# Channel products one tile per token slot, residuals loaded by tile

**Profile.** How to read it: one execution, slowest core, us unless ns; L and a number is a source line. 1 busy time by engine, 2 the same in 40 slices (tenths; PEclk the granted TensorE clock), 3 DMA queues, 4 the chain that set the end, 5 groups by cost and what they waited for, 6 DMA issues and landing times.

```text
span 652.3 us, 15313 instructions
## 1 busy us (share of the span) xinstructions
PE 637.2 (98%) x6254; PEld 611.8 (94%) x6254; DVE 343.9 (53%) x561; ACT 280.4 (43%) x572; POOL 256.2 (39%) x262
## 2 busy tenths in 40 slices
PE   9899999999999999999999999999999999999998
PEld 5778999999999999999999999998899999999997
DVE  7958774255564255564132277559655655463112
ACT  5755544234544234544233464547453544442000
POOL 6757852133323133323111747337534424432110
PEclk9999999999999999999999999999999999999999
DMA  9485212016103006101013415052514143320202
GB/s 320 141 322 196 94 47 85 2 32 234 48 3 129 2 32 234 48 3 38 1 37 105 151 61 169 25 146 49 131 39 123 41 105 73 82 71 19 73 0 73
DMA packets 47444, 58.50 MB, mean 90 GB/s; under 512 B 16784, under 2 KB 40848, under 8 KB 47376
## 3 DMA queue, kind: packets, MB, share of 16 engines
q1 hardware_dynamic: 47376, 57.54, 27.9%
HBM read 44.55 MB, written 9.44 MB: 83 GB/s over the span
## 4 chain that ended last, share of the span: by engine, by line
PE 91%; DVE 4%; issue 1%; ACT 1%; POOL 1%; DMA 1%; DVEq 0%; ACTq 0%
PE banks L782 24%; PE banks L812 23%; PE banks L1229 22%; PE banks L1114 5%; PE banks L1293 4%; PE banks L412 3%; PE banks L473 2%; PE banks L533 2%; PE banks L541 2%; PE banks L1621 1%; PE banks L727 1%; DVE whole L1160 1%; DMA stage<-w 1%; DVE cos_t L1166 1%; DVE tail L361 1%
## 5 line engine op out<-in xcount | busy, mean ns | idle before, releaser
L796 DVE SCALAR_TENSOR_TENSOR hidL<-banks,hidH 128x384 fp32r<-128x384 f32 x96 | 53.3, 555 | 104.5 <-ACT hidH L792 104.3
L782 PE MATMUL banks<-uH,w1H 128*128 128x384 f32 x288 | 100.5, 349 | 0.3 <-POOL w2L L238 0.3
L812 PE MATMUL banks<-hidH,w2H 128*128 128x384 f32 x288 | 96.8, 336 | 1.0 <-DVE u_t L754 0.5
L782 PE MATMUL banks<-uH,w1L 128*128 128x384 f32 x288 | 96.7, 336 | 0.0
L782 PE MATMUL banks<-uL,w1H 128*128 128x384 f32 x288 | 96.7, 336 | 0.0
L812 PE MATMUL banks<-hidH,w2L 128*128 128x384 f32 x288 | 96.6, 335 | 0.0
L812 PE MATMUL banks<-hidL,w2H 128*128 128x384 f32 x288 | 96.3, 334 | 0.0
L792 ACT ACTIVATE hidH<-banks 128x384 fp32r<-128x384 f32 x96 | 47.1, 490 | 77.6 <-PE banks L782 77.6
L398 POOL TENSOR_TENSOR k_end<-qka_sb,tail 112x384 f32<-112x384 f32 x32 | 30.7, 960 | 69.0 <-DVE tail L361 69.0
L782 PEld LDWEIGHTS banks<-uH,w1H 128*128 128x128 f32 x288 | 54.2, 188 | 2.5 <-POOL w2L L238 0.6
L812 PEld LDWEIGHTS banks<-hidH,w2H 128*128 128x128 f32 x288 | 54.1, 188 | 2.4 <-issue 1.7
(11 more groups left out here) (152 smaller groups left out, 1586.0 us busy)
## 6 DMA issues: line engine op xcount, KB each, us to landing
qka_sb<-qka SPq DMA_DIRECT2D x28, 582.5 KB, 6.5
v_sb<-v_nat SPq DMA_DIRECT2D x32, 144.0 KB, 6.0
stage<-w SPq DMA_DIRECT2D x6, 768.0 KB, 5.1
x_dram<-u_t SPq DMA_DIRECT2D x8, 576.0 KB, 3.5
x_f<-x_dram SPq DMA_DIRECT2D x24, 192.0 KB, 2.9
stage<-x_dram SPq DMA_DIRECT2D x8, 576.0 KB, 4.3
out_t<-stage SPq DMA_DIRECT2D x24, 192.0 KB, 1.9
stage<-tok_r_t SPq DMA_DIRECT2D x3, 768.0 KB, 4.4
```

The source lines that it names most:

```text
L782: last = nc.tensor.matmul(ps[:, 0:HALF], w[:, f, P * k:P * (k + 1)], x[half][:, k, :], start=(k == 0 and i == 0), stop=(k == DM_TILES - 1 ...
L796: nc.vector.scalar_tensor_tensor(hidL[s % 2][:], hid_ps[s % 2][:, 0:HALF], 0.0, hidH[s % 2][:].bitcast(F32), ALU.max, ALU.subtract).then_i ...
L812: last = nc.tensor.matmul(acc[m][:, 0:HALF], w[:, f, P * m:P * (m + 1)], x[s % 2][:], start=(f == 0 and i == 0), stop=(f == F_TILES - 1 an ...
```

**Old kernel.**

| What | Value |
|---|---|
| median of 3 runs | 654.39 us |
| time of the profiled execution | 654.03 us |
| span of its trace | 652.3 us |
| TensorE busy | 637.2 us (98%) |
| VectorE busy | 343.9 us (53%) |
| ScalarE busy | 280.4 us (43%) |
| GpSimd busy | 256.2 us (39%) |
| DMA moved | 58.50 MB, mean 90 GB/s |

**Reference program.**

```python
def _moe2_ref(x, w_theta, w_tok_r, w_tok_i, w_ch) -> np.ndarray:
    theta = x @ w_theta
    cos_t, sin_t = (np.cos(theta), np.sin(theta))
    zr = x * cos_t
    zi = x * sin_t
    yr = np.einsum('ts,bsd->btd', w_tok_r, zr)
    yi = np.einsum('ts,bsd->btd', w_tok_i, zi)
    y = yr + yi
    u = x + y
    return (u + np.maximum(u @ w_ch, 0.0)).astype(np.float32)
...
def reference(**kwargs):
...
    attn_out = _attn_ref(**attn_kwargs)
    B, H, S, D = attn_out.shape
    x = np.ascontiguousarray(attn_out.transpose(0, 2, 1, 3)).reshape(B, S, H * D)
    x = _moe_ref(x=x, **moe_kwargs)
    return _moe2_ref(x=x, **moe2_kwargs)
```

**Modification.** A slot takes one channel tile: tiles 0 and 1 of a batch in its slots 4 and 5, tiles 2 to 5 in slots 0 to 3 of the next batch. For the last batch tiles 2 to 5 come after the last token product. The functions take a tile in place of a half, and the residual is loaded by tile, each with its own semaphore (six in place of two).

```diff
-        def load_res(sp, b, half):
+        def load_res(sp, b, t):
+            half, m = divmod(t, DM_TILES)
             if b:
-                sp.wait_ge(S["fin_done"], 2 * DM_TILES * (b - 1) + DM_TILES * (half + 1) + START)
+                sp.wait_ge(S["fin_done"], 2 * DM_TILES * (b - 1) + t + 1 + START)
             else:
                 sp.wait_ge(S["wL_done"], TOK_I + half + 1 - EARLY)
-            sp.dma_start(x_res[half], x2_dram[b, :, :, HALF * half:HALF * (half + 1)]).then_inc(S[f"xr_in{half}"], 16)
+            sp.dma_start(x_res[half][:, m, :], x2_dram[b, :, m, HALF * half:HALF * (half + 1)]
+                         ).then_inc(S[f"xr_in{t}"], 16)
...
         def dve_u2(dve, b, j):
...
-            dve.wait_ge(S[f"xr_in{half}"], 16 * (b + 1))
+            dve.wait_ge(S[f"xr_in{j}"], 16 * (b + 1))
...
-        def pe_channel(pe, b, half):
+        def pe_channel(pe, b, t):
+            half, m = divmod(t, DM_TILES)
+            G = 2 * DM_TILES * b + t
             pe.wait_ge(S["u2L_done"], 2 * DM_TILES * b + DM_TILES * (half + 1))
-            for m in range(DM_TILES):
-                t = DM_TILES * half + m
-                G = 2 * DM_TILES * b + t
-                if G > 1:
-                    pe.wait_ge(S["fin_done"], G - 1 + START)
-                i = 0
-                for k in range(DM_TILES):
...
+            if G > 1:
+                pe.wait_ge(S["fin_done"], G - 1 + START)
+            i = 0
+            for k in range(DM_TILES):
+                for w, x in ((wchH, u2H), (wchH, u2L), (wchL, u2H)):
+                    last = nc.tensor.matmul(ch_ps[t % 2][:, 0:HALF], w[:, k, P * m:P * (m + 1)],
+                                            x[:, k, HALF * half:HALF * (half + 1)],
+                                            start=(i == 0), stop=(i == 3 * DM_TILES - 1))
+                    i += 1
+            last.then_inc(S["c_ready"], 1)
+
+        def dve_final(dve, b, t):
+            half, m = divmod(t, DM_TILES)
+            dve.wait_ge(S["c_ready"], 2 * DM_TILES * b + t + 1 + START)
+            wait(dve, S[f"out_done{t % 2}"], 16 * (DM_TILES * b + t // 2) + START)
...
-        LATE_CHANNEL, EARLY_CHANNEL = 1, 4
+        FIRST_CHANNEL = 4
...
         def channel_at(b, j):
-            if j == LATE_CHANNEL and b:
-                return b - 1, 1
-            if j == EARLY_CHANNEL and b + 1 < BATCH:
-                return b, 0
+            if j >= FIRST_CHANNEL:
+                return b, j - FIRST_CHANNEL
+            if b:
+                return b - 1, j + TOK_TILES - FIRST_CHANNEL
             return None
+
+        LEFT_OVER = range(TOK_TILES - FIRST_CHANNEL, 2 * DM_TILES)
...
-            for half in range(2):
-                pe_channel(pe, BATCH - 1, half)
+            for t in LEFT_OVER:
+                pe_channel(pe, BATCH - 1, t)
...
-            for half in range(2):
-                load_res(sp, 0, half)
+            for t in range(2 * DM_TILES):
+                load_res(sp, 0, t)
             turn_planes(sp, 1, 0)
...
-                        late, half = channel_at(b, j)
-                        store_out(sp, late, half)
-                        load_res(sp, late + 1, half)
+                        of, t = channel_at(b, j)
+                        store_out(sp, of, t)
+                        if of + 1 < BATCH:
+                            load_res(sp, of + 1, t)
```

More of the change, by code:

```diff
@@ L136, in mixer_kernel @@
             h_ready hidH_done hidL_done acc_ready x2_done x2_out0 x2_out1
-xf_in0 xf_in1 xf_in2 xH_done xL_done xr_in0 xr_in1 xt_ready planes_done planes_in0 planes_in1 x_td_done
+xf_in0 xf_in1 xf_in2 xH_done xL_done xr_in0 xr_in1 xr_in2 xr_in3 xr_in4 xr_in5 xt_ready planes_done planes_in0 planes_in1 x_td_done
             th_ready turns_done whole_done r1_done r2_done angle_done sin_done abs_done cos_done zp_done
@@ new lines, in pe_channel, with store_out @@
+            last.then_inc(S["c_ready"], 1)
[3 more added lines that the diff above has]
+            wait(dve, S[f"out_done{t % 2}"], 16 * (DM_TILES * b + t // 2) + START)
+            nc.vector.scalar_tensor_tensor(out_sb[t % 2], ch_ps[t % 2][:, 0:HALF], 0.0, x_res[half][:, m, :],
+                                           ALU.max, ALU.add).then_inc(S["fin_done"], 1)
+        def store_out(sp, b, t):
+            half, m = divmod(t, DM_TILES)
+            sp.wait_ge(S["fin_done"], 2 * DM_TILES * b + t + 1 + START)
+            sp.dma_start(out_t[b, P * m:P * (m + 1), HALF * half:HALF * (half + 1)], out_sb[t % 2]
+                         ).then_inc(S[f"out_done{t % 2}"], 16)
@@ L1374, in token_dve @@
             dve_u2(dve, BATCH - 1, TOK_TILES - 1)
-            for half in range(2):
-                dve_final(dve, BATCH - 1, half)
+            for t in LEFT_OVER:
+                dve_final(dve, BATCH - 1, t)
         def token_pool(pool):
@@ L1400, in token_sp @@
                     if channel_at(b, j):
-                        late, half = channel_at(b, j)
-                        store_out(sp, late, half)
-                        load_res(sp, late + 1, half)
-            for half in range(2):
-                store_out(sp, BATCH - 1, half)
+                        of, t = channel_at(b, j)
+                        store_out(sp, of, t)
+                        if of + 1 < BATCH:
+                            load_res(sp, of + 1, t)
+            for t in LEFT_OVER:
+                store_out(sp, BATCH - 1, t)
         def act_small_hi(act, part):
```

**After the run.** New time over old: 0.9931, so faster.

The kernel after takes 649.82 us (649.32 to 650.07, 4 runs), against 654.37 us before in the same session: a ratio of 0.9931, 95% interval 0.9914 to 0.9948.

A forecast was written before the change was run, and what follows sets the result against it. TensorE was taken to set the pace from slot 3 of batch 0 on. The sum was 654.4 - 3.9 (five waits gone) + 1.0 (wait for u2L at the end) = 651.5 us, range 650.7 to 652.9.

The forecast's parts named there:

- Why VectorE read the bank so late: Slots shared with theta: VectorE reads the first tile's bank only after that slot's angle operations, at 464.44 us; TensorE resumes at 465.04.
- the first term: Channel matmuls from 425 us on: all five TensorE waits for an earlier tile's final VectorE operation go, minus 3.9 us.
- The give-back at the end: Last token tile: only channel tile 2 of half 0 still hides making u2L, so TensorE waits about 1.0 us.
- no new wait would come in the slots: The 20 slots now holding one tile: no new waits expected; the contrary case was 0.3 us each, adding 6.0 us.
- The wait of theta on xL: Slots of batch 0 said to be bounded by VectorE, ahead of the change: the 1.4 us wait stays.

**Why the gain was larger than predicted.**

The forecast was 654.4 - 3.9 + 1.0 = 651.5 us: five waits of TensorE go, and one of about 1.0 us comes at the end. Measured were 649.82 us.

**The main cause of the gain.** In the kernel before, three channel tiles that shared a slot had two PSUM banks between them, so the third waited for VectorE to read the first one's bank, five times in the kernel, 3.9 us of idle time in all. With one tile per slot a bank is free long before it is wanted, and those waits are gone. That the bank is the cause is shown: the old order of three tiles together, given a third bank, took 648.24 us against 654.08. The loads by tile are not the cause: in the old order they alone gave 653.79 us, and without them the new order took 649.87 us, as the whole change did. Why VectorE read the bank so late is only read from the timeline: in its order of work the angle operations of that slot stand first. No run moved them.

**The step that failed is the size of the first term: "all five waits should go: minus 3.9 us".** The mechanism was right, but the sum took the rows of waits for their cost, and what went is worth 5.2 us. A row of waits counts idle time from the end of the matmul before, while in a stream the next matmul begins 0.17 us before that end; and the first matmul after a wait is 0.1 us longer. A wait of this stream so costs its row plus about 0.25 us. Four pairs of traces give it, each as the difference in the length of the stage less the idle rows (3.92 us is the sum of 1.60, 0.56, 0.55, 0.58 and 0.63, and 3.34 and 1.48 us are made of waits of 0.65 and 0.74): (217.69 - 212.48 - 3.92) / 5 = 0.26 us for five waits that a third bank removed, (213.55 - 212.45 - 0.81) = 0.29 us for the wait at the end, (216.98 - 212.48 - 3.34) / 5 = 0.23 us for five that were added at the end, (215.50 - 213.55 - 1.48) / 2 = 0.24 us for two that were added in the new order. So the first term should have been 3.9 + 5 x 0.26 = 5.2 us; the 1.3 us of restarts were left out.

The Trainium skill, in "TensorE: Matmul & The Clock Gate" under "Step-by-step: what each phase is for", says that in a stream the drain of one matmul overlaps the fill of the next. The traces agree: 0.34 us from begin to end, 0.17 us from begin to begin.

**The give-back at the end was right.** A wait of about 1.0 us was forecast for u2L of the last token tile: one channel tile hides the making of it only in part, where three did before. Its row is 0.81 us, and with all six tiles of the last batch put at the end, which hides it, the stage became 1.10 us shorter. Here the estimate was counted from begin to begin and left out only the longer restart, so it came close.

**That no new wait would come in the slots was right.** In the kernel after TensorE waits nowhere in the 20 slots that hold a tile; with a single bank in place of two (652.09 us) it did not either.

**The wait of theta on xL was explained wrongly.** TensorE's theta products wait twice for xL, the low part of x that GpSimd makes. The forecast that the change leaves this alone held: 1.4 us before and after. But it was said to lie in slots that VectorE bounds. With the six tiles at the end, x split into its high and low parts one slot earlier and the channel tiles one slot later, the stage went from 212.45 to 210.57 us, 1.9 us, which is what those two waits cost with their restarts (1.4 + 2 x 0.27). In the kernel before VectorE was 96% busy there, from 440 to 452 us, and it was still not what held TensorE up.

**The sum again.** In the traces: 3.9 + 5 x 0.27 - 1.1 = 4.15 us, against 217.69 - 213.55 = 4.14 us. The medians differ by 4.6 us in one session and 4.0 us in another. Of the miss, 651.5 - 649.8 = 1.7 us, the restarts are 1.3 us; the rest, up to 0.5 us, is scatter of the medians. Part of that lies ahead of the token stage: two traces of the kernel after differ by 1.4 us in when the stage begins and by less than 0.1 us in its length.

**What to carry to other kernels.**

Where a stream of TensorE is fed from n banks, do not queue n + 1 tiles behind a reader that has other work first: space the tiles out or add a bank, and keep enough independent work behind the last input to cover its making (here 2.5 us, two channel tiles and not one). To price a wait of a matmul stream, compare begin to begin with the usual pitch and not the idle row: here the rows showed 3.9 us of 5.2, and for a wait of 0.65 us about seven tenths of what it cost. After each wait removed look for the next in line: here three rounds took 4.1, 1.1 and 1.9 us off the stage.

**What the hardware showed that was not expected.**

In the old order of three tiles together, one bank in place of two gave 685.19 us, and the granted clock fell from 2.4 to 1.2 GHz five times, once in each slot that has theta and three tiles. It fell in or behind the first bank wait of the slot: in the first group it was at half at the end of 3.14 us of idle time, in the other four it fell 0.9 to 1.4 us after the end of 2.13 to 2.21 us, ahead of the next wait. With 94 matmuls at half clock, 0.15 us longer each, this cost about 14 us of the 39.0 by which the stage is longer than with three banks. The two waits of 0.65 us in the slot without theta, and the five of 0.65 to 0.74 us among the last six tiles, left it full: the first matmul behind each took 0.41 to 0.45 us.

In the kernel before, the VectorE operation that makes `whole`, a step on the way from theta to its sine and cosine, took 0.38 to 1.01 us in the twelve slots of batches 1 and 2, median 0.67; in the kernel after it took 0.36 to 0.38 us there. (In slots 4 and 5 of batch 0 it was long in the kernel after too, 1.21 and 0.77 us.) In a slot of the kernel before in which it took 0.95 us, GpSimd made u2L at the same time:

```profile
490.77 1.02 POOL L1279 TENSOR_TENSOR u2L<-stage,u2H 128x384 fp32r<-128x384 f32 x1
...
491.06 0.95 DVE L1160 TENSOR_SCALAR whole<-turns 128x384 f32<-128x384 f32 x1
```

The GpSimd operation ended 0.22 us before the VectorE one. So it is in all twelve of these slots: the VectorE operation ends 0.21 to 0.23 us after the GpSimd operation that was under way when it began, whether the two overlap for 0.16 us (0.38 us long) or for 0.80 us (1.01 us long). It lies in the chain ahead of the final operation that TensorE waited for, and the four shorter waits were 0.55 to 0.63 us long, as much as it was longer than 0.38 us in the same slots (0.56 to 0.63 us). That GpSimd is what stretches it is argued from such rows and was not tried. The Trainium skill, in "VectorE: DVE Perf Modes" under "Two Vector instructions with no wait between them", says that an operation in a 2-port mode reads through a second SBUF interface that GpSimd shares; no run here shows that this is the reason.
